# Counts of two selection phases straight into one bank: 34 single-column products a level, dense fillers beside them

### Which function is being tuned?

```python
def reference(...):
    attn_out = _attn_ref(q, k, v, S1, S2)   # linear attention on products of two projections
    x = attn_out.transpose(0, 2, 1, 3).reshape(B * S, H * D)      # 4352 tokens x 128
    x = _moe_ref(x, w_gate, w1, w2)
    return _moe2_ref(x, phi, w1, w2)        # soft slots, 8 experts x 4 slots

def _moe_ref(x, w_gate, w1, w2):            # 8 experts, cap = 4352 / 8 = 544 tokens each
    logits = x @ w_gate
    order = np.argsort(-logits.flatten())
    ...
    for idx in order:                       # best pair first; a full expert takes no more
        tok, e = (int(idx) // E, int(idx) % E)
        if assigned[tok] >= 0 or counts[e] >= cap:
            continue
        assigned[tok] = e
        counts[e] += 1
    ...
    for e in range(E):
        mask = assigned == e
        out[mask] = np.maximum(x[mask] @ w1[e], 0.0) @ w2[e]
```

### What was edited?

In phases 0 and 1 (`i < DIRECT`) the count of a level is summed straight into the bank in which the picked counts stood: after the product for the capacity, one product for each of the 34 tiles, with the tile's own column of steps as weights (every 4th or 2nd column of `above`, 32 or 64 of them) and the tile's 8 mask columns moving. The 9 or 17 packed products, the copy of the partial sums and the 4 or 2 picking products go. The comparisons are written in three pieces in place of two. `fill` now issues products of 512 bf16 columns whose result nobody reads: 22 ahead of phase 0, 8 ahead of phase 1, and in each level 1 ahead of the flags and 4 after the digit. Phases 2 to 6 are as before. The thresholds and waits on VectorE follow.

```diff
+DIRECT = 2
+FILL_FIRST, FILL_TIE, FILL_FLAGS, FILL_DIGIT = 22, 8, 1, 4
...
+def pieces(i, groups):
+
+    n = 3 if isinstance(i, int) and i < DIRECT else 2
+    edges = [-(-groups * k // n) for k in range(n + 1)]
+    return list(zip(edges[:-1], edges[1:]))
+
+
+def pieces_until(i, l):
+
+    return LEVELS * sum(len(pieces(j, 9)) for j in range(i)) + len(pieces(i, 9)) * l
...
-                def fill(count):
+                def fill(count, fillers=0):
                     if network:
                         products(i - 2, issued[0], issued[0] + count)
                         issued[0] += count
-
-                fill(FIRST)
+                    else:
+                        keep_warm(2, fillers)
+
+                fill(FIRST, FILL_TIE if i else FILL_FIRST)
...
-                    for g in range(groups):
-                        if g in (0, (groups + 1) // 2):
-                            pe.wait_ge(S["above_ready"], 2 * LEVELS * i + (2 * l + (g > 0) + 1))
-                        mm = pe.matmul(psum[:, 0, 0:side * EXPERTS], above[:, g * P:(g + 1) * P],
-                                       mask_pad[:, :, g * side:(g + 1) * side],
-                                       start=g == 0, stop=g == groups - 1)
-                    mm.then_inc(S["partial_ready"], 1)
-                    if listing and l == 0:
-                        rank_members(i - 1, 0)
-                    fill(WHILE_COPY[l])
-                    if listing and l == 3:
-                        pick_members(i - 1)
-                    pe.wait_ge(S["partial_copied"], LEVELS * i + (l + 1))
-                    pe.matmul(psum[0:J, 0, 0:EXPERTS], ones_h[:, 0:J], minus_cap[:], start=True, stop=False)
-                    for c in range(side):
-                        mm = pe.matmul(psum[0:J, 0, 0:EXPERTS], pick[:, c, :],
-                                       partial[:, 0:side * EXPERTS].rearrange("p (e c) -> p e c", c=side)[:, :, c],
-                                       start=False, stop=c == side - 1)
-                    mm.then_inc(S["counts_ready"], 1)
+                    if i < DIRECT:
+                        for n, (a, z) in enumerate(pieces(i, groups)):
+                            pe.wait_ge(S["above_ready"], pieces_until(i, l) + n + 1)
+                            if n == 0:
+                                pe.matmul(psum[0:J, 0, 0:EXPERTS], ones_h[:, 0:J], minus_cap[:], start=True, stop=False)
+                            for t in range(a * side, min(z * side, TILES)):
+                                g, c = t // side, t % side
+                                mm = pe.matmul(psum[0:J, 0, 0:EXPERTS],
+                                               above[:, g * P:(g + 1) * P].rearrange("p (j c) -> p j c", c=side)[:, :, c],
+                                               mask_pad[:, :, t], start=False, stop=t == TILES - 1)
+                        mm.then_inc(S["counts_ready"], 1)
+                        if listing and l == 0:
+                            rank_members(i - 1, 0)
+                        if listing and l == 3:
+                            pick_members(i - 1)
+                    else:
...
+                        pe.wait_ge(S["partial_copied"], LEVELS * (i - DIRECT) + (l + 1))
...
+                    fill(WHILE_FLAGS[l], FILL_FLAGS)
...
+                    fill(WHILE_DIGIT[l], FILL_DIGIT)
...
-                a, z = ((0, (groups + 1) // 2), ((groups + 1) // 2, groups))[part]
+                a, z = pieces(i, groups)[part]
...
-                    dve.wait_ge(S["partial_ready"], LEVELS * i + (l + 1))
-                    dve.tensor_copy(partial[:, 0:side * EXPERTS], psum[:, 0, 0:side * EXPERTS])\
-                        .then_inc(S["partial_copied"], 1)
+                    if i >= DIRECT:
+                        dve.wait_ge(S["partial_ready"], LEVELS * (i - DIRECT) + (l + 1))
+                        dve.tensor_copy(partial[:, 0:side * EXPERTS], psum[:, 0, 0:side * EXPERTS])\
+                            .then_inc(S["partial_copied"], 1)
                     while_counts(i, l, listing, network)
...
```

More of the change, by code:

```diff
@@ L624, in phase @@
-                    mm.then_inc(S["counts_ready"], 1)
+                    if i < DIRECT:
[14 more added lines that the diff above has]
+                    else:
+                        for n, (a, z) in enumerate(pieces(i, groups)):
+                            pe.wait_ge(S["above_ready"], pieces_until(i, l) + n + 1)
+                            for g in range(a, z):
+                                mm = pe.matmul(psum[:, 0, 0:side * EXPERTS], above[:, g * P:(g + 1) * P],
+                                               mask_pad[:, :, g * side:(g + 1) * side],
+                                               start=g == 0, stop=g == groups - 1)
+                        mm.then_inc(S["partial_ready"], 1)
+                        if listing and l == 0:
+                            rank_members(i - 1, 0)
+                        fill(WHILE_COPY[l])
+                        if listing and l == 3:
+                            pick_members(i - 1)
+                        pe.wait_ge(S["partial_copied"], LEVELS * (i - DIRECT) + (l + 1))
+                        pe.matmul(psum[0:J, 0, 0:EXPERTS], ones_h[:, 0:J], minus_cap[:], start=True, stop=False)
+                        for c in range(side):
+                            mm = pe.matmul(psum[0:J, 0, 0:EXPERTS], pick[:, c, :],
+                                           partial[:, 0:side * EXPERTS].rearrange("p (e c) -> p e c", c=side)[:, :, c],
+                                           start=False, stop=c == side - 1)
+                        mm.then_inc(S["counts_ready"], 1)
@@ L628, in phase @@
                                       flags[0:2 ** DIGITS[d], d, :], start=d == 0, stop=False)
-                    fill(WHILE_FLAGS[l])
+                    fill(WHILE_FLAGS[l], FILL_FLAGS)
                     pe.wait_ge(S["flag_ready"], LEVELS * i + (l + 1))
@@ L635, in phase @@
                               start=True, stop=True).then_inc(S["digit_ready"], 1)
-                    fill(WHILE_DIGIT[l])
+                    fill(WHILE_DIGIT[l], FILL_DIGIT)
                     if listing and l == 2:
@@ L1114, in first_digit, with thresholds @@
                 after(did(dve.tensor_scalar(digit, current[:, 0], 2.0 ** -SHIFTS[0], TO_FLOOR[0], ALU.mult, ALU.add)))
-            def thresholds(l, part):
+            def thresholds(i, l, part):
                 side, groups = packing(DIGITS[l])
                 steps = {4: steps4, 2: steps2}[side]
-                a, z = ((0, (groups + 1) // 2), ((groups + 1) // 2, groups))[part]
+                a, z = pieces(i, groups)[part]
                 shape = [P, z - a, 2 ** DIGITS[l], side]
@@ L1188, in phase @@
                     if l:
-                        thresholds(l, 0)
-                        thresholds(l, 1)
+                        for part in range(len(pieces(i, groups))):
+                            thresholds(i, l, part)
                     if l == 2:
@@ L1242, in phase @@
                 first_digit()
-                thresholds(0, 0)
+                thresholds(i + 1, 0, 0)
                 dve.wait_ge(S["tieranks_ready"], i + 1)
@@ L1259, in phase @@
                 dve.tensor_tensor(mask, rankx[:], by_token(label), ALU.is_equal).then_inc(S["mask_ready"], 1)
-                thresholds(0, 1)
+                for part in range(1, len(pieces(i + 1, 9))):
+                    thresholds(i + 1, 0, part)
                 after(did(dve.tensor_tensor(taken[:], newly[:], label_was[:], ALU.mult)))
@@ L1283, in _ @@
             first_digit()
-            thresholds(0, 0)
-            thresholds(0, 1)
+            for part in range(len(pieces(0, 9))):
+                thresholds(0, 0, part)
             values(PAIRS - 2)
```

### Where does the old version spend its time?

How to read it: one execution, slowest core, us unless ns; L and a number is a source line. 1 busy time by engine, 2 the same in 40 slices (tenths; PEclk the granted TensorE clock), 3 DMA queues, 4 the chain that set the end, 5 groups by cost and what they waited for, 6 DMA issues and landing times.

```text
span 327.9 us, 6920 instructions
## 1 busy us (share of the span) xinstructions
PE 284.7 (87%) x2652; PEld 218.4 (67%) x2655; DVE 207.1 (63%) x855; ACT 93.2 (28%) x218; POOL 89.3 (27%) x104
## 2 busy tenths in 40 slices
PE   7999999913434499999999999999989999999992
PEld 4999899902323367677677677677667787775472
DVE  5534479986898858787788788787784000402254
ACT  3231244300000022242242242242242534443342
POOL 5000100000002400551551551551546371503200
PEclk9558999965555579999999999999999999999997
DMA  7999903302020130130130130140143310000207
GB/s 230 402 422 422 375 4 93 102 11 72 0 100 29 35 130 0 36 129 10 34 119 23 35 126 14 35 124 14 37 128 93 87 32 3 11 0 6 72 4 272
DMA packets 15280, 31.76 MB, mean 97 GB/s; under 512 B 2832, under 2 KB 8848, under 8 KB 14224
## 3 DMA queue, kind: packets, MB, share of 16 engines
q1 hardware_dynamic: 12112, 28.01, 23.8%
q0 software_dynamic: 2560, 2.79, 3.2%
q10 hardware_dynamic: 576, 0.52, 0.5%
HBM read 26.30 MB, written 5.01 MB: 95 GB/s over the span
## 4 chain that ended last, share of the span: by engine, by line
PE 73%; DVE 17%; issue 3%; DMA 2%; ACT 2%; POOL 1%; SPq 1%; DVEq 0%; ACTq 0%; POOLq 0%
PE psum L518 20%; PE psum L526 20%; PE psum L421 5%; PE psum L609 4%; PE psum L545 4%; PE psum L435 4%; DVE feats L1122 3%; DVE feats L946 2%; DMA kq_sb<-kT 2%; PE psum L619 2%; POOL kq_sb L374 1%; PE psum L689 1%; DVE x L1035 1%; PE psum L568 1%; PE psum L555 1%
## 5 line engine op out<-in xcount | busy, mean ns | idle before, releaser
L374 POOL DMA_INDIRECT kq_sb<-x_by_token,tokens x40 | 42.7, 1066 | 112.7 <-DVE tokens L1101 96.8
L829 ACT ACTIVATE v_flat<-psum 128x544 f32<-128x544 f32 x64 | 39.8, 623 | 94.2 <-PE psum L518 94.2
L384 POOL DMA_INDIRECT slot_logits_by_token<-kq_sb,tokens x40 | 40.5, 1014 | 57.0 <-ACT kq_sb L851 47.0
L1122 DVE TENSOR_TENSOR feats<-digit_pad,steps 128x640 bf16<-128x640 int16 (+1 forms) x86 | 43.3, 537 | 0.3
L518 PE MATMUL psum<-kq_sb 128*128 128x272 f32 x128 | 40.0, 427 | 1.1 <-ACT kq_sb L822 0.9
L609 PE MATMUL psum<-mask_pad,feats 128*128 128x32 bf16 (+1 forms) x490 | 21.5, 179 | 20.9 <-DVE feats L1122 18.0
L526 PE MATMUL psum<-v_flat,kq_sb 128*128 128x272 f32 x128 | 39.2, 414 | 0.0
L526 PE MATMUL psum<-v_flat 128*128 128x272 f32 x128 | 37.9, 411 | 0.4 <-ACT v_flat L829 0.4
L518 PE MATMUL psum<-kq_sb,v_flat 128*128 128x272 f32 x128 | 37.4, 410 | 0.2 <-ACT kq_sb L872 0.2
L609 PEld LDWEIGHTS psum<-mask_pad,feats 128*128 128x128 bf16 x490 | 18.7, 99 | 27.6 <-DVE feats L1122 12.8
L518 PEld LDWEIGHTS psum<-kq_sb 128*128 128x128 f32 x128 | 22.8, 197 | 6.7 <-issue 2.3
(11 more groups left out here) (231 smaller groups left out, 448.5 us busy)
## 6 DMA issues: line engine op xcount, KB each, us to landing
u_sb<-u SPq DMA_DIRECT2D x8, 1024.0 KB, 18.9
kq_sb<-wts SPq DMA_DIRECT2D x8, 512.0 KB, 5.0
v_flat<-wts SPq DMA_DIRECT2D x8, 512.0 KB, 3.8
kq_sb<-qT SPq DMA_DIRECT2D x4, 512.0 KB, 9.7
x_by_token<-x SPq DMA_DIRECT2D x4, 512.0 KB, 3.2
kq_sb<-kT SPq DMA_DIRECT2D x3, 512.0 KB, 7.4
v_flat<-v SPq DMA_DIRECT2D x3, 512.0 KB, 8.2
out<-x SPq DMA_DIRECT2D x6, 256.0 KB, 2.8
```

Source lines behind the costliest of these rows:

```text
L374: pool.indirect_dma_start(out=xg[0:rows, b, :], out_offset=None, in_=x_dram, in_offset=bass.IndirectOffsetOnAxis(ap=tokens[0:rows, which, ...
L384: pool.indirect_dma_start(out=l2_dram, out_offset=bass.IndirectOffsetOnAxis(ap=tokens[0:rows, which, b:b + 1], axis=0), in_=l2_now[0:rows, ...
L829: act.activation(hT[:, f % 2].rearrange("p (b t) -> p b t", b=2), psum[:, 2 + 2 * (f % 2):4 + 2 * (f % 2), 0:HALF], ACT.Relu)\
L1122: dve.tensor_tensor(above[:, a * P:z * P].rearrange("p (g j c) -> p g j c", j=shape[2], c=side), digit_pad[:, a * side:z * side].rearrange ...
```

### How long did it take before?

| what | before |
|---|---|
| time, median of 3 runs | 331.52 us |
| the profiled execution: own time / span | 329.76 us / 327.9 us |
| PE busy | 284.7 us, 87% |
| DVE busy | 207.1 us, 63% |
| ACT busy | 93.2 us, 28% |
| POOL busy | 89.3 us, 27% |
| chain that ended last, by engine | PE 73%, DVE 17%, issue 3%, DMA 2%, ACT 2% |

### What happened to the run time?

Run time went up by 1.9%.

| | before | after |
|---|---|---|
| time, median | 331.69 us (331.15 to 333.22, 4 runs) | 337.99 us (335.30 to 340.59, 4 runs) |
| ratio to before | | 1.0191, 95% interval 1.0126 to 1.0257 |
| span of the profiled execution | 327.9 us | 338.9 us |
| first mask of phase 0, on VectorE | 69.87 us | 71.43 us |
| phase 0, from mask to mask | 22.56 us | 26.38 us |

The kernel became slower by 1.9%, about 6.3 us. The profile shows the slowest of its four executions (340.59 us), which counts as a slow run and is left out of the ratio, so its sizes may be a little too large; the mean clock of this execution, 0.919, lies among those of the other three (0.898 to 0.928). Of its 11.0 us of longer span, 9.8 lie in phases 0 and 1 (3.82 and 5.97), 1.56 ahead of them, nearly all of it there before the change's first filler at 66.88 us, and the rest of the program gives back about 0.35.

A forecast was written before the change was run, and what follows sets the result against it. Phases 0 and 1 were taken as a VectorE-TensorE chain, with TensorE nearly always busy from phase 2 on. Savings of 2.1 (phase 0) + 1.2 (phase 1) + 0.7 (clock) = 4.0 us gave 327.5 us, range 325.0 to 331.8.

The forecast's parts named there:

- the strongest to the other side: Phases 0 and 1: fillers too thin, clock halves, products held back some 0.5 us in twelve levels; near 334 us, slower 0.18.
- direct gain: Phases 0 and 1: one VectorE-TensorE round trip less behind each level's comparisons, saving 2.1 us in phase 0, 1.2 in phase 1.
- with fillers it should stay full through both phases: TensorE's clock in phases 0 and 1: fillers keep it full, so phase 2's network starts at full speed, another 0.7 us.
- The fillers' own length: Behind each digit: four fillers, by 1.16 us for four network products, end near the first piece of comparisons.
- a plain level: Level where VectorE has no other work for the gap: flags 0.6 to 0.7 us behind comparisons, 0.4 us saved.
- The full clock for the network of phase 2, 0.7 us,: Start of phase 2: the network begins at full speed because fillers held the clock before it, saving 0.7 us.

### Why was the prediction wrong?

The forecast was 327.5 us, faster; measured were 337.99 us, slower by 1.9%. The way on which it went was the one that the prediction had named as the strongest to the other side, with a chance of 0.18 and 334 us: the clock falls to half, each filler takes twice as long, and the four behind a digit hold the products back by some 0.5 us in each of twelve levels. It was still too small. Its 334 us come out as the time before, 331.5, plus 6.0 us, less the forecast's direct gain of 3.3 us, which did not come; and a held level with digits of 5 bits lost 0.84 us, not 0.5, though only eight levels of the twelve were held.

The main cause: the fillers did not keep TensorE's clock up, and at 1.2 GHz they held back the counts that wait behind them on the same engine. The clock fell to half some 4.5 us into phase 0 (0.96 in the second from 75 us, 0.50 in the next) although TensorE was busy 18.4 of 20 us there. The four fillers behind each digit then took 1.87 us in place of 1.03, and the products began 1.24 us after the comparisons had begun, in place of 0.40 without fillers. The eight fillers ahead of phase 1 held its first product back too: it came 1.87 us behind the mask, against 0.36 us without fillers. The number that shows it: with all fillers taken out and the rest of the change left in, the kernel took 331.0 us, 0.9986 of the time before (interval 0.9962 to 1.0010). With two fillers behind the digit in place of four it took 333.14 us, and with more of them (29 in place of 22 ahead of phase 0, 9 in place of 8 ahead of phase 1, 5 in place of 4 behind a digit), so that the clock stayed at 1.00 through both phases of the profiled execution, 331.29 us beside 331.24 for the kernel before. And with the fillers put into the kernel before, whose counts are packed, four fillers held a level back while the clock was at half (products 1.10 us behind the comparisons) and did not while it was full (0.54 us). Why the clock fell stays open.

**The step that failed: "with fillers it should stay full through both phases".** It rested on one row, a clock of 0.93 in a second that began over 1 us after TensorE had gone idle. That row tells how late the clock falls after work ends; it says nothing of what mixture of work and gaps holds it up. In the changed kernel no gap of TensorE between 66.9 and 123 us was longer than 1.53 us, and it fell all the same. Nor is a gap needed to keep it down: from 77 to 99 us the profile shows TensorE busy without one, at 0.50. The Trainium skill tells of a similar case in "TensorE: Matmul & The Clock Gate", section "A second HAM failure mode: psum-queue depth-cycling": there the engine idles briefly between groups of products, often enough that its clock goes up and down. The traces here agree on the up and down: in phase 1 of the changed kernel it rose to 1.00 behind the eight fillers ahead of that phase and was back at 0.50 by 104 us. That gaps were the reason here they do not show.

**The fillers' own length** was sized well for full clock: four take 1.03 us, and by a row of 1.16 us for four network products I had put their end near the first piece of comparisons. The sizing had no margin for half clock, and with that a wrong guess on the clock became a loss, not a missing gain.

**The direct gain of 3.3 us in the two phases** was mis-sized as well: the run without fillers shows 0.1% less time than before, which cannot be told from nothing. I took it that only the last ten of the 34 products would be left when the comparisons end, for 0.4 us saved in a plain level. In a 5-bit level without fillers the products take 1.13 us and start 0.45 us into 0.89 us of comparisons, so that 0.69 us of them are left at the end: 0.2 us saved (2.77 to 2.57 us). In a 6-bit level, which I had not costed apart, 34 loads of 64 weight columns take 1.96 us at half clock, longer than the comparisons, and the level grows by 0.26 us (3.34 to 3.60). Eight of the one and four of the other, if all were like these two, make 0.6 us of gain; the two phases measured 43.86 us, against 43.96 before.

The Trainium skill gives columns / 1.2 as the nanoseconds of a weight load, in "TensorE: Matmul & The Clock Gate", section "LDWEIGHTS (loading the stationary operand)", which makes an estimate of 53 ns for 64 columns. The trace agrees at half clock, where 34 products take 1.96 us in all and one of them 0.20 us, so that (1.96 - 0.20) / 33 = 53 ns go by from one to the next, and not at full clock, where the same 34 products take 1.31 us, 34 ns each.

**The full clock for the network of phase 2, 0.7 us,** came for its first products only, and was lost again. Where the fillers held the clock through phases 0 and 1, TensorE then idled 0.87 us for the gathered rows and 0.91 us for the copy behind them. The network's first four products took 1.23 us (2.15 before), and then the clock stood at 0.50 until 124 us, where the kernel before had it back from 119 us on. Phase 2 took 27.80 us from mask to mask, against 27.45 before.

That fillers and direct counts are worse together than apart (fillers alone beside the packed counts: 334.4 us, ratio 1.0088; direct counts alone: 0.9986; both: 1.0191) fits the clock, which was lower with both (0.60 and 0.58 in the two stretches, against 0.83 and 0.66 with fillers alone). Which property of the stream sets it, the columns or the gaps, the runs do not separate: denser fillers held it, in a run that changed three numbers at once.

### What carries over to other kernels?

Work that is put on an engine only to keep its clock up should fit its gap at the lower clock too; otherwise, when the clock falls anyway, it queues ahead of the work that it was to speed up. Before trading a few wide products and a round trip for many narrow ones, count all of them at their pace from the moment when the first operand is ready, for each shape: here that pace was 28 to 53 ns a product, for 8 moving columns. And look for the wait that comes after the stretch: here TensorE waited for a gather just before the work for which its clock was kept up, and the clock fell 1 us into that work.

### What did the runs show of the hardware?

- The share of time in which the profile shows TensorE busy does not tell its clock. In the changed kernel it was busy in all of the 22 us from 77 to 99 us, and the clock stood at 0.50; with denser fillers it was busy 19.85 of 20 and 20.39 of 22 us, and the clock stood at 1.00.
- 34 products of 8 moving columns with 32 weight columns take 1.13 to 1.28 us at half clock and 1.26 to 1.27 us at full clock: they gained nothing from the clock. With 64 weight columns they take 1.96 and 1.31 us.
- The full clock was worth something only in the levels in which the products are the longer part. With it a 6-bit level took 2.92 us, and 3.60 us at half clock without fillers; a 5-bit level took 2.90 us, held back by the fillers, and 2.57 us. In sum the two phases took 44.19 and 43.86 us.
